# Block matrix products ahead of routed experts: one early weight load, and small work moved between VectorE, ScalarE and GpSimd

## The edit

- On SyncE, the load of the first up weights of the second group is issued ahead of the store of the last output weights of the first group.
- The low parts of the leading expert's weights are made by VectorE, in 16 pieces of 128x512, two in each block from f = 3 to f = 10 of the third group, and no longer by GpSimd in four instructions of 128x2048.
- The eight copies of gate columns move from GpSimd to ScalarE: two in block 1 and six in block 2 of the second group. The load they read waits for the second block's up weights.
- The sums of token blocks stay on GpSimd, each in four pieces of 128x192, each sum at a place of its own between the blocks.

```diff
--- before.py
+++ after.py
@@ -272,6 +272,16 @@
         eng.tensor_tensor(self.part(expert, n, 1), self.raw_of(expert, n)[:, :],
                           self.part(expert, n, 0).bitcast(F32), ALU.subtract).then_inc(self.s_wl, 1)
 
+    def split_lead_low(self, dve, piece):
+
+        n, part = piece // KD, piece % KD
+        at = slice(512 * part, 512 * part + 512)
+        dve.wait_ge(self.s_wh, n + 1)
+        ins = dve.tensor_tensor(self.whl[:, 0, n, 1, at], self.raw_lead[n][:, at],
+                                self.whl[:, 0, n, 0, at].bitcast(F32), ALU.subtract)
+        if part == KD - 1:
+            ins.then_inc(self.s_wl, 1)
+
     def up_product(self, pe, lead, loads, j, n):
 
 
@@ -527,18 +537,15 @@
                           xs[g % 2][:, i, 0, :, :].bitcast(F32), ALU.subtract).then_inc(s_xsl, 1)
 
     def block_sum(pool, g, i):
+
         (x11, x12), (x21, x22) = halves[g]
-        sums = x_sums[g % 2]
-        if i == T1:
-            ins = pool.tensor_tensor(sums[T1][:, :, :], x12, x11, ALU.subtract)
-        if i == T3:
-            ins = pool.tensor_tensor(sums[T3][:, :, :], x22, x12, ALU.subtract)
-        if i == T2:
-            pool.wait_ge(s_t, 4 * g + SUMMED[T1])
-            ins = pool.tensor_tensor(sums[T2][:, :, :], x22, sums[T1][:, :, :], ALU.subtract)
-        if i == T4:
-            pool.wait_ge(s_t, 4 * g + SUMMED[T2])
-            ins = pool.tensor_tensor(sums[T4][:, :, :], x21, sums[T2][:, :, :], ALU.subtract)
+        sums = [t[:, :, :] for t in x_sums[g % 2]]
+        if i in (T2, T4):
+            pool.wait_ge(s_t, 4 * g + SUMMED[T1 if i == T2 else T2])
+        a, b = {T1: (x12, x11), T3: (x22, x12), T2: (x22, sums[T1]), T4: (x21, sums[T2])}[i]
+        for c in range(KD // 2):
+            for at in (slice(0, HALF // 2), slice(HALF // 2, HALF)):
+                ins = pool.tensor_tensor(sums[i][:, c, at], a[:, c, at], b[:, c, at], ALU.subtract)
         ins.then_inc(s_t, 1)
 
     strassen = dict(product=product, p1=p1, p6=p6, v_sum=v_sum, keep_p1=keep_p1, keep_p6=keep_p6, keep_v=keep_v,
@@ -1160,18 +1167,23 @@
             sp.wait_ge(s_wh, f + 1)
             sp.wait_ge(s_wl, f + 1)
             strassen["store_up"](sp, f, f % 2)
-        for f in range(FB - 2, FB):
+
+        def store_last_out(f):
             sp.wait_ge(s_oh, f + 1)
             sp.wait_ge(s_ol, f + 1)
             strassen["store_out"](sp, f, f % 2)
+        store_last_out(FB - 2)
 
         def loaded(g, Fi, Fp, par, where, f):
-            if g == 1 and where in ("first", "second"):
+            early = g == 1 and where in ("first", "second")
+            if early:
                 sp.wait_ge(s_up_stored[par], 16 * (FB // 2))
 
             sp.wait_ge(s_p, PRODUCTS * (Fi - 1))
             strassen["load_up_parts"](sp, f, par)
-            if g == 1 and where in ("first", "second"):
+            if early and par == 0:
+                store_last_out(FB - 1)
+            if early:
                 sp.wait_ge(s_out_stored[par], 16 * (FB // 2))
             sp.wait_ge(s_x2, TILES * (Fi - 1))
             strassen["load_out_parts"](sp, f, par)
@@ -1221,6 +1233,13 @@
             act.wait_ge(s_x2t, i + 1)
             n = TILE_ORDER[i]
             act.activation(x2T[:, n, :], bank[n][:, :], ACT.Copy).then_inc(s_x2ta, 1)
+
+        def gate_columns(experts):
+
+            act.wait_ge(s_ol, FB)
+            act.wait_ge(s_wga, 16)
+            for e in experts:
+                act.activation(wg_all[:, e, :], wg_loaded[:, :, e], ACT.Copy).then_inc(s_wgc, 1)
 
         def exponentials(g):
             act.wait_ge(s_dif, g + 1)
@@ -1246,6 +1265,8 @@
                 if splitting:
                     strassen["high_sums"](act, Fi + 1, 1 - par)
                 strassen["keep_v"](act, g, Fi, A)
+                if g == 1 and f in (1, 2):
+                    gate_columns(range(2) if f == 1 else range(2, E))
                 if g + 1 < GROUPS and 0 <= f - BLOCKS_FROM < PRODUCTS:
                     strassen["block_high"](act, g + 1, strassen["order"][f - BLOCKS_FROM])
                 if g == 0:
@@ -1285,13 +1306,12 @@
         pool.memset(onehot[:, :, :], 0.0).then_inc(s_const, 1)
 
         for F in range(2, FB):
+            if 4 <= F < 8:
+
+                pool.wait_ge(s_xh, ALL)
+                pool.wait_ge(s_p, PRODUCTS * (F - 2) + 3)
+                strassen["block_sum"](pool, 1, strassen["order"][F - 1])
             strassen["weight_sums"](pool, F, F % 2, 32 * (F // 2 + 1))
-            if F in (5, 6):
-
-                pool.wait_ge(s_p, PRODUCTS)
-                pool.wait_ge(s_xh, ALL)
-                for i in strassen["order"][2 * F - 7:2 * F - 5]:
-                    strassen["block_sum"](pool, 1, i)
 
         pool.wait_ge(s_xsl, 2 * PRODUCTS)
         for i in range(TILES):
@@ -1301,14 +1321,11 @@
             pool.memset(ex.xg[0][i][:, :], 0.0).then_inc(ex.s_clean, 1)
 
         pool.wait_ge(s_p, PRODUCTS * FB)
+        pool.wait_ge(s_up_loaded[1], 16)
         pool.dma_start(wg_loaded[:, :, :], w_gate.partition_broadcast(P)).then_inc(s_wga, 16)
-
-        pool.wait_ge(s_ol, FB)
-        pool.wait_ge(s_wga, 16)
-        for e in range(E):
-            pool.tensor_copy(wg_all[:, e, :], wg_loaded[:, :, e]).then_inc(s_wgc, 1)
         pool.wait_ge(s_wgc, E)
-        for i in (T1, T3, T2, T4):
+        for n, i in enumerate(strassen["order"][KD - 1:]):
+            pool.wait_ge(s_p, PRODUCTS * (FB + 3 + n) + 3)
             strassen["block_sum"](pool, 2, i)
 
         for g in range(GROUPS):
@@ -1317,8 +1334,6 @@
                 pool.wait_ge(ex.s_slot_a, 1)
                 pool.wait_ge(s_row[0], 16)
                 ex.gather(pool, 0, x2_rows)
-                for n in range(QUARTERS):
-                    ex.split_low(pool, 0, n)
 
             pool.wait_ge(s_gate, g + 1)
             pool.wait_ge(s_x2a, 3 * g + 3)
@@ -1582,6 +1597,9 @@
                     gates(g - 1)
                 if dotting:
                     dots(g - 1, e, range(1, 4))
+                if g == GROUPS - 1 and 3 <= f < 3 + 2 * QUARTERS:
+                    for n in range(2):
+                        ex.split_lead_low(dve, 2 * (f - 3) + n)
                 if g + 1 < GROUPS and 0 <= f - BLOCKS_FROM - 1 < PRODUCTS:
                     strassen["block_low"](dve, g + 1, strassen["order"][f - BLOCKS_FROM - 1])
                 if g and ending:
```

## What the kernel has to compute

```python
# x: 2304 x 512, the output of the attention
a = x @ w_a                      # 512 x 1536
b = x @ w_b
x = (a * b) @ w_out              # 1536 x 512
logits = x @ w_gate + modality_bias[modality_id]      # 2304 x 8
e_idx = argmax(logits)
out[mask_e] = gate_w * (relu(x[mask_e] @ w1[e]) @ w2[e])   # for each expert e
```

## Baseline

| | before |
|---|---|
| time, median of 3 runs | 770.4 us (767.28 to 770.77) |
| the profiled execution: its own time, its span | 772.06 us, 770.2 us |
| TensorE busy | 743.7 us (97%) |
| VectorE, ScalarE, GpSimd busy | 456.7, 226.8, 186.7 us |
| chain that ended last, share of TensorE | 88% |
| TensorE idle for a load of up weights, all in one wait | 6.9 us |
| TensorE idle for VectorE (L1347 in 6 waits, L1339 in 3) | 8.2 and 2.3 us |
| SyncE: last store of L401 ready, first load of L405 issued | 224.5 us, 225.04 us |
| GpSimd, low parts of the leading expert (L272): starts | 418.96, 432.90, 458.12, 483.34 us, 4.5 to 4.6 us each |
| granted clock of TensorE in 234 to 240, 425 to 430, 440 to 458 us | 0.57, 0.50, 1.00 |

### Its profile

The page is one execution under the profiler, slowest core; times in us unless marked ns, Lnnn a source line. Parts: engine busy times, 40 slices in busy tenths (PEclk is TensorE's granted clock), DMA queues, the critical chain, the costliest instruction groups (busy, mean ns, idle before and its releaser), DMA issues.

```text
span 770.2 us, 13867 instructions
## 1 busy us (share of the span) xinstructions
PE 743.7 (97%) x4767; PEld 675.7 (88%) x4769; DVE 456.7 (59%) x989; ACT 226.8 (29%) x424; POOL 186.7 (24%) x190
## 2 busy tenths in 40 slices
PE   9999999999978999999998899999999999999996
PEld 5888898899978999999997798898989898998984
DVE  3456677878745677776568777766673532444221
ACT  2445443543412122222231222223112331422111
POOL 2579325523305300000004220200022122130311
PEclk9999999999997999999999899999999999999999
DMA  9999467777857565577587456460224432150000
GB/s 202 238 228 182 170 242 249 277 239 259 330 198 290 203 244 168 201 245 253 200 300 264 164 214 247 175 233 1 83 63 172 140 107 96 42 187 16 29 27 16
DMA packets 83667, 138.55 MB, mean 180 GB/s; under 512 B 46366, under 2 KB 63134, under 8 KB 78880
## 3 DMA queue, kind: packets, MB, share of 16 engines
q1 hardware_dynamic: 64496, 117.83, 46.1%
q0 software_dynamic: 4544, 16.33, 6.2%
q10 hardware_dynamic: 14576, 3.74, 2.8%
HBM read 100.89 MB, written 38.05 MB: 180 GB/s over the span
## 4 chain that ended last, share of the span: by engine, by line
PE 88%; DVE 4%; SPq 3%; issue 2%; DMA 2%; ACT 0%; POOL 0%; POOLq 0%; ACTq 0%; DVEq 0%
PE wide L475 32%; PE bank L1654 17%; PE bank L2335 14%; PE bank L281 13%; DVE unread L1379 2%; PE bank L933 2%; PE wide L998 2%; SPq L677 1%; PE wide L965 1%; DMA w_up_both<-w_up_parts 1%; PE bank L475 1%; PE bank L988 1%; PE wide L326 1%; PE bank L898 1%; DMA v_nat<-in_v_dram 1%
## 5 line engine op out<-in xcount | busy, mean ns | idle before, releaser
L475 PE MATMUL wide<-xs,w_up_both 128*128 128x384 f32 x1470 | 278.0, 343 | 17.3 <-DVE c L1347 8.2
L475 PEld LDWEIGHTS wide<-xs,w_up_both 128*128 128x128 f32 x1470 | 264.7, 192 | 26.5 <-DVE c L1347 10.1
L1654 PE MATMUL bank<-w_out_both,hh 128*128 128x512 f32 x432 | 134.7, 393 | 0.0
L1654 PEld LDWEIGHTS bank<-w_out_both,hh 128*128 128x128 f32 x432 | 80.0, 188 | 13.0
L1654 PE MATMUL bank<-w_out_both,hl 128*128 128x512 f32 x216 | 85.5, 396 | 0.0
L281 PE MATMUL bank<-xTh,expert_whl 128*128 128x384 f32 x320 | 82.2, 335 | 0.0
L2335 PE MATMUL bank<-expert_whl,hTh 128*128 128x512 f32 (+1 forms) x256 | 79.9, 393 | 0.0
L1379 DVE CUSTOM_DVE_ANT_0 unread<-x,wg_all 128x512 f32<-128x512 f32 x96 | 75.6, 787 | 1.1
L1208 ACT ACTIVATE hh<-p 128x384 fp32r<-128x384 f32 x36 | 19.0, 526 | 147.7 <-DVE p L1341 147.7
L2232 DVE SCALAR_TENSOR_TENSOR hTl<-bank,hTh 128x384 fp32r<-128x384 f32 x40 | 22.3, 557 | 61.6 <-ACT hTh L2143 58.2
L281 PEld LDWEIGHTS bank<-xTh,expert_whl 128*128 128x128 f32 x320 | 57.8, 188 | 0.2
(11 more groups left out here) (311 smaller groups left out, 1079.7 us busy)
## 6 DMA issues: line engine op xcount, KB each, us to landing
w_up_both<-w_up_parts SPq DMA_DIRECT2D x24, 1792.0 KB, 7.9
w_up_parts<-w_up_both SPq DMA_DIRECT2D x12, 1792.0 KB, 9.1
w_out_both<-w_out_parts SPq DMA_DIRECT2D x24, 512.0 KB, 3.4
expert_raw<-in_moe_w_dram SPq DMA_DIRECT2D x8, 1024.0 KB, 5.3
w_out_parts<-w_out_both SPq DMA_DIRECT2D x12, 512.0 KB, 3.8
x_rows<-x POOLq DMA_DIRECT2D x3, 1548.0 KB, 7.6
q_nat<-in_q_dram SPq DMA_DIRECT2D x16, 256.0 KB, 6.0
lead_raw<-in_moe_w_dram SPq DMA_DIRECT2D x4, 1024.0 KB, 6.1
```

Source lines behind the costliest of these rows:

```text
L475: last = pe.matmul(ps[:, 0:HALF], w[par][:, at], xs[g % 2][:, X_OF[n], part, c, :], start=(start and last is None), stop=(stop and c == 1 ...
L1654: last = pe.matmul(bank[i][:, :], a[par][:, at], w[par], start=(start and n == 0), stop=(stop and n == 2), skip_group_check=True)
```

## Timing with the edit

Faster: a run takes 3.0% less time than it did.

| | before | after |
|---|---|---|
| time, median | 770.4 us (767.28 to 770.77) | 746.57 us (745.91 to 747.73) |
| ratio | | 0.9701, 95% interval 0.9672 to 0.9730 |
| the profiled execution: its own time, its span | 772.06, 770.2 us | 745.91, 744.1 us |
| TensorE busy | 743.7 us (97%) | 733.4 us (99%) |
| VectorE, ScalarE, GpSimd busy | 456.7, 226.8, 186.7 us | 447.8, 235.5, 170.9 us |

The kernel is faster by 3%, 23.8 us. TensorE does the same matmuls; its idle time and its time at the lower of its two clocks (1.2 in place of 2.4 GHz) are what went: its busy time fell by 10.3 us, the rest was idle time. VectorE got 11 us of new work and is busy for 9 us less, which says that much of its busy time before was waiting inside instructions.

What follows compares the result with a forecast made beforehand. The prediction took TensorE, busy 97% of the span, to bound the kernel where the change acts. Its terms gave 770.4 - 9.5 - 14.5 + 2 = 748.4 us; it predicted 748 us, with 8 in 10 between 744 and 756.

Steps and rivals of the forecast that it cites:

- The early load gives 9.5 us: Start of the second group: TensorE's weight wait and slow products after it cost 9.5 us; nearly all should go.
- The third group gives 14.5 us: Third group: six blocks lose 14.5 us beside GpSimd's 4.6 us instructions; with low parts on VectorE this goes.
- 1 us for the 11 us of new work on VectorE: Eight third-group blocks: two pieces each, mostly in VectorE's 1.60 us idle ahead of v_sum, add 1 us to TensorE's path.
- 1 us for the gate columns on ScalarE: Gate columns: up to 4 us of ScalarE work in one block, plus a load to wait for, cost 1 us.
- 0 us for the sums in pieces: First group: sums in pieces save at most the 2 us of waits left there; none was counted.

## Afterwards

### Why the prediction was right, and where a term was off

The main cause of the 23.8 us: GpSimd's float32 work no longer holds VectorE up where TensorE waits for VectorE. In the kernel before, beside one GpSimd instruction of 4.5 to 4.6 us in each of four blocks of the third group, a VectorE instruction of 0.56 us (hl, the low parts of a block's hidden values) took 5.27 us, or one of 0.69 us (a dot product for the gate) took 3.9 us; TensorE stood 8.4 us for VectorE there and ran twice at the lower clock behind it (granted clock 0.50 in 425 to 430 us, 0.67 in 490 to 495 us), 14.5 us in all, and all of it went. The second cause: the second group's first weights no longer stand in a queue behind a store, 9.5 us less 2.6 us of new loss in the next blocks. The first group gave 2.4 us. In the kernel's time the parts, each alone on the kernel before, measured 12.2 us (low parts of the leading expert on VectorE; interval 8.6 to 15.6), 6.5 us (early load; 4.1 to 8.7) and 4.8 us (sums in pieces and moved; 2.8 to 6.9). They add up to 23.5 us, but with intervals this wide that they meet the 23.8 us is in part chance. The fourth part, the gate columns on ScalarE, gained nothing: with them back on GpSimd the changed kernel took 745.3 us, against 746.6 us, not separated by the times.

- **The early load gives 9.5 us: right in size, with a condition I had not seen.** The forecast was that issuing the second group's first load ahead of a store would bring back all that TensorE lost there. In the changed kernel the two blocks that lay 21.03 us apart lie 11.49 us apart (an undisturbed block takes 11.51 us). Alone, though, the early load gained 6.1 us over these and the next blocks: TensorE and VectorE came about 9 us earlier, GpSimd's sums 2.8 us later, so that the sums ran beside VectorE's dot products (2.3 us for one of 0.68) and cost two waits of 1.97 and 0.87 us. In the changed kernel, where the sums had moved too, no such wait is left.
- **The third group gives 14.5 us: right.** Six blocks went from 83.57 to 69.12 us, and to 69.2 us with the low parts on VectorE as the only edit. That GpSimd's long instructions hold VectorE up was the forecast's cause, and it holds: GpSimd out of the way, nothing is lost. Their length was the smaller part of it: with the same work on GpSimd in 16 pieces the six blocks still took 80.2 us, 3.3 us less, and the kernel 767.0 us.
- **1 us for the 11 us of new work on VectorE: too much.** In each block its two pieces stand where VectorE had 1.60 us of idle time (ahead of v_sum) and leave 0.39 us, and the six blocks are within 0.1 us of undisturbed ones.
- **1 us for the gate columns on ScalarE: too little, 2.6 us.** The four blocks at the start of the second group take 48.6 us in place of 46.0. I had counted up to 4 us of work in one block; a copy takes 1.24 us and six of them 6.81 us. And the load that these copies read, which I named and did not price apart, cost more: held back until the second block's weights had landed, it left ScalarE idle for 5.6 us, which gave 1.66 us on TensorE. With the load not held back, the four blocks took 46.7 us and the kernel 745.0 us. With the copies back on GpSimd they took 48.0 us.
- **0 us for the sums in pieces: too little, and the term furthest off.** I took the two waits of 2.0 us that the one trace showed as the most that they could save, and then wrote 0 even for these. They gave 2.4 us between the two profiles (117.7 to 115.3 us over ten blocks of the first group), and 4.8 us in the kernel's time as the only edit. Other executions lose more there than the one that I read: four with whole sums took 118.5 us on average, up to 119.1. That places 3.2 of the 4.8 us; the rest is within the interval and not placed. Whether the cutting or the new places did it is not shown.

That 748 us came so near to 746.6 us is in part luck. The sums and the pieces came out better than the sum by 2.4 and 1.0 us, the gate columns worse by 1.6 us, and these offset each other in part. The losses were also read in one execution, of 772.1 us, and taken from a median of 770.4 us: in two other kernels that left the third group as it was, its six blocks took 82.3 and 82.4 us and not 83.6.

The Trainium skill (SBUF — State Buffer, section "Who interferes with whom") says that a VectorE instruction with two inputs in SBUF contends with a GpSimd instruction that reads SBUF, and by its section "Summary: rules for kernel authors" the second to issue "fully blocks" until the first finishes; by the former section one SBUF input outside certain modes does not contend. This case agrees on who is hit: beside a GpSimd sum of 2.29 us the two-SBUF-input hl took 2.19 us, and instructions with an operand from PSUM kept 0.55 us. On the order and the length it agrees only in part. Where hl took 5.27 us, its recorded start lies 0.3 us ahead of the GpSimd instruction that held it. And with four GpSimd pieces of 1.2 us back to back, VectorE got in between them in three places of four, and in the fourth stood 5.67 us through all of them.

### What to carry to other kernels

Read a slow VectorE instruction against GpSimd's timeline before you believe VectorE is short of time: here it took on 11 us of GpSimd's work and was busy for less. Take GpSimd's reading of SBUF away from the engine that the critical one waits for, or put it where VectorE works from PSUM; cutting it in pieces gave back only 3.3 of 14.5 us where it was tried alone. (With GpSimd's sums cut and also moved, TensorE's two waits beside them went; which of the two did it is open.) That GpSimd can be placed against VectorE's work from PSUM is a suggestion; no run tried it by itself. When a stall is removed, everything behind it shifts against work that is timed by something else, so look for what now meets (the sums and the dot products, the gate load and ScalarE), and judge a small term by more than one execution.

### What the runs showed of the hardware that I had not expected

- Four GpSimd instructions back to back, 4.96 us in all, held one VectorE instruction for 5.67 us, though at three other places in the same kernel the two engines took turns.
- Cutting GpSimd's sums in four made them longer: a sum of 128x768 took 1.8 to 2.5 us, its pieces of 128x192 at least 0.59 us and up to 1.85 us each, 40.2 us in place of 24.7 us for all twelve sums.
- ScalarE and GpSimd take the same time, 1.2 us, for one copy of a 128x512 column set with a step of 8 elements (ScalarE 1.19 to 1.25 us; GpSimd from 1.16 us, and up to 1.67 us beside VectorE's dot products).
- In three of eight profiled executions a spell at the lower clock behind the third group cost 1.6 us, whatever the kernel.
